# Turning gathered token tiles on VectorE instead of TensorE in the last stage of an attention and expert kernel

### Which function is being tuned?

```python
x = attention(q, k, v, bias)                      # [2304, 512]
for e in range(8):                                # one expert for each token
    mask = e_idx == e
    h = np.maximum(x[mask] @ w1[e], 0.0)
    out[mask] = gate_w[mask, None] * (h @ w2[e])
# the last stage, n_tokens 2304, d_model 512, d_ff 768
h = np.maximum(np.maximum(x @ w1, x @ w2), x @ w3)
return h @ w_out
```

### What was edited?

From block 1 on, each tile is gathered by four indirect DMAs, each of 128 rows of a quarter (128 columns, 512 bytes), so that VectorE's turning of 32x32 blocks leaves the tile turned whole. The rows of `moe2_w1`, `moe2_w2` and `moe2_w3` are reordered ahead of the launch to fit. A small table of rows and gates goes to DRAM and back, to have it by quarters. Block 0 is still turned by TensorE; ScalarE writes its scaled tiles to the buffers of block 1 in the new order, and the gathers of block 1 wait until these are turned. ScalarE scales the later tiles in four pieces.

```diff
+    for name in ("moe2_w1", "moe2_w2", "moe2_w3"):
+        weight = arrays[name]
+        arrays[name] = np.ascontiguousarray(weight.reshape(QUADRANTS, KD, HIDDEN, FF2).transpose(1, 0, 2, 3)).reshape(weight.shape)
...
+            sp.wait_ge(tables_made, ALL_MADE)
+            sp.dma_start(tables_dram, by_token[:].rearrange("p n t -> p (n t)")).then_inc(tables_sent, 16)
+            for t in range(TABLES_AT, SLOT_TILES):
+                if t == TABLES_AT + 1:
+                    sp.wait_ge(tables_sent, 16)
+                    for a in range(QUADRANTS):
+                        sp.dma_start(by_quarter[a * HIDDEN:(a + 1) * HIDDEN].rearrange("i g n t -> i g (n t)"),
+                                     tables_dram.rearrange("(g i) x -> i g x", i=HIDDEN)).then_inc(tables_back, 16)
+                store(t, t % 2)
...
                 for j in range(JT):
                     t, n = b * JT + j, b % 2 * JT + j
-                    if b >= 2:
-                        pool.wait_ge(y_turned, t - 2 * JT + 1)
-                    nc.gpsimd.indirect_dma_start(y_rows[n], None, result_dram[0:(m + 1) * P, :],
-                                                 bass.IndirectOffsetOnAxis(ap=row_table(t), axis=0))\
-                        .then_inc(gathered[b % 2], 16)
+                    if b:
+                        pool.wait_ge(y_turned, JT if b == 1 else t - 2 * JT + 1)
+                    if b == 0:
...
+                        continue
+                    quarters = result_dram[0:(m + 1) * P, :].rearrange("s (a e) -> (s a) e", a=QUADRANTS)
+                    for g in range(QUADRANTS):
+                        nc.gpsimd.indirect_dma_start(y_rows[n][:, g * P:(g + 1) * P], None, quarters,
+                                                     bass.IndirectOffsetOnAxis(ap=rows_of[:, g, t:t + 1], axis=0))\
+                            .then_inc(gathered[b % 2], 16)
...
             def scale(b):
-                act.wait_ge(gathered[b % 2], 16 * JT * (b // 2 + 1))
+                act.wait_ge(gathered[b % 2], 16 * JT * (QUADRANTS * (b // 2 + b % 2) + (b % 2 == 0)))
                 for j in range(JT):
                     t, n = b * JT + j, b % 2 * JT + j
-                    nc.scalar.activation(y_rows[n], y_rows[n], ACT.Copy, scale=gate_table(t)).then_inc(scaled, 1)
+                    if b == 0:
+                        nc.scalar.activation(y_rows[JT + j].rearrange("p (c a i) -> p a c i", a=QUADRANTS, c=KD),
+                                             y_rows[n].rearrange("p (a c i) -> p a c i", a=QUADRANTS, c=KD),
+                                             ACT.Copy, scale=by_token[:, 1, t:t + 1]).then_inc(scaled, 1)
+                        continue
+                    for g in range(QUADRANTS):
+                        part = y_rows[n][:, g * P:(g + 1) * P]
+                        last = nc.scalar.activation(part, part, ACT.Copy, scale=by_quarter[:, g, 1, t:t + 1])
+                    last.then_inc(scaled, 1)
...
                 last_hidden(b)
-                if b + 1 < BLOCKS:
-                    turn_y(b + 1, range(2))
-                    last_output(b, range(1))
-                    turn_y(b + 1, range(2, JT))
-                    last_output(b, range(1, JT))
-                else:
-                    last_output(b, range(JT))
+                last_output(b, range(JT))
...
             def yT_out(b):
                 for j in range(JT):
+                    t = b * JT + j
...
+                        turned_y = yT_ps[t % 2].rearrange("p (g c i) -> p c g i", g=QUADRANTS, c=KD)
+                        dve.wait_ge(scaled, t + 1)
+                        dve.wait_ge(yT_done, t - 1)
+                        nc.vector.transpose(yT_ps[t % 2], y_rows[b % 2 * JT + j]).then_inc(y_turned, 1)
```

More of the change, by code:

```diff
@@ L1064, in routing_constants @@
         "out_row": out_rows() - ID_SHIFT,
+        "quarter": np.arange(P)[:, None] // HIDDEN,
     }
@@ L1119, in build_moe @@
     numbers_dram = nc.inline_tensor(np.broadcast_to(np.arange(P, dtype=np.float16)[None, :, None], (P, P, T)).copy(), name="numbers").ap()
+    tables_dram = nc.dram_tensor("rows_and_gates", [P, 2 * T], F32).ap()
     with ExitStack() as ctx:
@@ L1155, in build_moe @@
         compact = kept("compact", [P, TC], I32)
-        out_row_of, slot_row_of = (kept(name, [P, TC], I32) for name in ("out_row_of", "slot_row_of"))
-        gate_of = kept("gate_of", [P, TC])
+        out_row_of = kept("out_row_of", [P, TC], I32)
+        by_token = kept("by_token", [P, 2, T])
+        by_quarter = kept("by_quarter", [P, QUADRANTS, 2, T])
+        rows_of = by_quarter[:, :, 0, :].bitcast(I32)
+        first_rows = kept("first_rows", [P, JT], I32)
         assert kept.end[0] <= inputs["const_at"] + 4 * inputs["at"]["ones"].stop
@@ L1210, in build_moe @@
         gathered = [sem(f"y_gathered{n}") for n in range(2)]
+        tables_sent, tables_back, rows_made = sem("tables_sent"), sem("tables_back"), sem("rows_by_quarter_made")
         scaled, y_turned, yT_near, yT_done = sem("y_scaled"), sem("y_turned"), sem("yT_near"), sem("yT_done")
@@ L1222, in build_moe @@
         INVERT_AT = X_ROWS
+        TABLES_AT, ALL_MADE, ROWS_AT = INVERT_AT + 4, 6, INVERT_AT + 6
+        assert TABLES_AT % 2 == 0
         def c(name):
@@ L1256, in results_until @@
             return min(b * JT + JT - 1 + E - 1 + JT, SLOT_TILES - 1) if b < BLOCKS - 1 else SLOT_TILES - 1
[L1258 to L1262, removed]
         def early_loads(sp, o_filled):
@@ L1279, in store @@
                 sp.dma_start(result_dram[bass.ds(t * P, P), :], y[r][:]).then_inc(stored[r], 16)
-            with sp.Fori(0, PAIRS_OF_TILES) as it:
+            with sp.Fori(0, TABLES_AT // 2) as it:
                 for r in range(2):
                     store(2 * it + r, r)
-            store(SLOT_TILES - 1, 0)
+            sp.wait_ge(tables_made, ALL_MADE)
[7 more added lines that the diff above has]
+                store(t, t % 2)
             sp.wait_ge(w1_done, HALF_LOADS * (E + 2))
@@ L1335, in y_gather @@
                     t, n = b * JT + j, b % 2 * JT + j
-                    if b >= 2:
-                        pool.wait_ge(y_turned, t - 2 * JT + 1)
-                    nc.gpsimd.indirect_dma_start(y_rows[n], None, result_dram[0:(m + 1) * P, :],
-                                                 bass.IndirectOffsetOnAxis(ap=row_table(t), axis=0))\
-                        .then_inc(gathered[b % 2], 16)
+                    if b:
+                        pool.wait_ge(y_turned, JT if b == 1 else t - 2 * JT + 1)
+                    if b == 0:
+                        nc.gpsimd.indirect_dma_start(y_rows[n], None, result_dram[0:(m + 1) * P, :],
+                                                     bass.IndirectOffsetOnAxis(ap=first_rows[:, t:t + 1], axis=0))\
+                            .then_inc(gathered[0], 16)
+                        continue
[4 more added lines that the diff above has]
+                            .then_inc(gathered[b % 2], 16)
             def put_out(b):
@@ L1347, in put_out @@
                                                  o[:, j, :], None).then_inc(out_stored[j], 16)
-            pool.wait_ge(tables_made, 3)
+            pool.wait_ge(tables_made, ALL_MADE)
             y_gather(0)
@@ L1352, in gpsimd_part @@
                 rests(E, part)
+            pool.wait_ge(rows_made, 1)
             y_gather(1)
@@ L1433, in scalar_part @@
             nears(E, 0, half_group(E, 1))
-            act.wait_ge(tables_made, 3)
+            act.wait_ge(tables_made, ALL_MADE)
             scale(0)
@@ L1440, in scalar_part @@
             nc.scalar.copy(wo[:, 0], ring[:, 0:KF2, :]).then_inc(wo_near, 1)
+            act.wait_ge(tables_back, 16 * QUADRANTS)
             for b in range(BLOCKS):
@@ L1538, in invert, with turn_first_y @@
                 last.then_inc(ways_summed, 1)
[L1540 to L1547, removed]
+            def turn_first_y():
+                for j in range(JT):
+                    pe.wait_ge(scaled, j + 1)
+                    if j < 2:
                         pe.wait_ge(x_T_done, SLOT_TILES - 1 + j)
[L1549 to L1552, removed]
                     else:
-                        pe.wait_ge(yT_done, b * JT)
+                        pe.wait_ge(tables_made, ALL_MADE)
                     for d in range(KD):
-                        last = nc.tensor.transpose(y_bank(b, j)[:, d * P:(d + 1) * P], y_rows[b % 2 * JT + j][:, d * P:(d + 1) * P],
-                                                   ident[:])
+                        last = nc.tensor.transpose(yT_ps[j][:, d * P:(d + 1) * P], y_rows[JT + j][:, d * P:(d + 1) * P], ident[:])
                     last.then_inc(y_turned, 1)
@@ L1609, in tensor_part @@
                 turn_hidden(t)
-            turn_y(0, range(JT))
+            turn_first_y()
             result(SLOT_TILES - 1, True)
@@ L1798, in inversion @@
```

(24 more changed lines are left out.)

### What does the profiler show before the change?

One profiled execution on the slowest core, in us unless ns is written; L12 is line 12 of the kernel. 1 busy time (PEld: TensorE's weight loads), 2 busy tenths in 40 slices (PEclk: granted clock), 3 DMA queues, 4 the chain that ended last, 5 costly groups with the idle time before them and its releaser, 6 DMA issues.

```text
span 943.4 us, 25032 instructions
## 1 busy us (share of the span) xinstructions
PE 883.6 (94%) x9803; PEld 757.7 (80%) x9803; DVE 540.2 (57%) x1008; ACT 342.1 (36%) x750; POOL 329.0 (35%) x346
## 2 busy tenths in 40 slices
PE   6877889989998799999999999999999999999998
PEld 3456667777777578888888888889999999999997
DVE  7986989999996764444444654454424142233231
ACT  7974767877775234220002231243010101111000
POOL 0237664324421598640003672776310202010100
PEclk9987999999999899999999999999999999999999
DMA  4779777887766786630002561563110102000001
GB/s 159 271 230 282 197 196 197 207 233 205 196 161 214 262 268 210 192 112 23 24 23 75 165 208 34 159 187 124 50 51 12 57 1 67 1 34 1 34 1 34
DMA packets 71611, 121.59 MB, mean 129 GB/s; under 512 B 26648, under 2 KB 30888, under 8 KB 69496
## 3 DMA queue, kind: packets, MB, share of 16 engines
q1 hardware_dynamic: 47336, 74.50, 27.2%
q10 hardware_dynamic: 18784, 30.56, 11.0%
q0 software_dynamic: 5424, 15.58, 5.0%
HBM read 93.71 MB, written 26.90 MB: 128 GB/s over the span
## 4 chain that ended last, share of the span: by engine, by line
PE 68%; DVE 11%; issue 7%; DMA 4%; POOL 4%; ACT 3%; SPq 1%; DVEq 1%; ACTq 1%; POOLq 0%
PE moe_banks L1573 24%; PE moe_banks L1528 13%; PE moe_banks L1494 13%; PE moe_banks L1590 8%; PE o_ps L675 4%; DVE hid L153 4%; DVE pT L787 3%; POOL slots L1302 3%; PE s_ps L639 2%; PE moe_banks L1512 2%; DVE probs L775 2%; DMA bias<-bias_table 1%; PE moe_banks L1476 1%; DMA bias_table<-staged 1%; DMA x_behind<-x_rows_by_tile,source 1%
## 5 line engine op out<-in xcount | busy, mean ns | idle before, releaser
L1302 POOL TENSOR_TENSOR slots<-x_tok,slots 128x512 fp32r<-128x512 f32 (+1 forms) x116 | 140.8, 1250 | 152.7 <-ACT slots L1393 152.5
L1573 PE MATMUL moe_banks<-yT,slots 128*128 128x384 f32 x1080 | 193.2, 334 | 0.0
L1573 PEld LDWEIGHTS moe_banks<-yT,slots 128*128 128x128 f32 x1080 | 187.9, 188 | 0.5
L1393 ACT CAST slots<-x_tok 128x512 fp32r<-128x512 f32 (+1 forms) x116 | 67.6, 602 | 242.9 <-PE moe_banks L1494 125.1
L1494 PE MATMUL moe_banks<-slots,xT 128*128 x600 | 144.9, 397 | 1.5 <-POOL slots L1302 0.9
L1528 PE MATMUL moe_banks<-slots,hT 128*128 x600 | 140.4, 390 | 1.0 <-POOL slots L1302 0.6
L829 ACT ACTIVATE probs<-probs,negmax 128x576 f32<-128x576 f32 x144 | 111.1, 772 | 61.2 <-DVE negmax L775 59.9
L1528 PEld LDWEIGHTS moe_banks<-slots,hT 128*128 128x128 f32 x600 | 112.5, 188 | 24.8 <-issue 1.6
L1494 PEld LDWEIGHTS moe_banks<-slots,xT 128*128 128x128 f32 x600 | 111.7, 190 | 25.0 <-issue 2.2
L775 DVE CUSTOM_DVE_ANT_0 probs<-s_ps,bias 128x576 f32<-128x576 f32 x144 | 103.4, 751 | 23.7 <-PE s_ps L639 14.4
L675 PE MATMUL o_ps<-pT,v_raw 32*64 32x160 f32 (+1 forms) x4608 | 98.6, 296 | 13.0 <-issue 6.0
(11 more groups left out here) (185 smaller groups left out, 1016.8 us busy)
## 6 DMA issues: line engine op xcount, KB each, us to landing
x_tok<-in_moe_w ACTq DMA_DIRECT2D x96, 256.0 KB, 3.1
v_raw<-in_v SPq DMA_DIRECT2D x64, 288.0 KB, 5.5
bias_table<-staged SPq DMA_DIRECT2D x36, 296.0 KB, 2.8
bias<-bias_table SPq DMA_DIRECT2D x32, 288.0 KB, 5.9
result_rows<-y SPq DMA_DIRECT2D x25, 256.0 KB, 2.0
q_raw<-in_q SPq DMA_DIRECT2D x16, 320.0 KB, 4.0
k_raw<-in_k SPq DMA_DIRECT2D x16, 288.0 KB, 3.1
x_tok<-in_moe_w ACTq DMA_DIRECT2D x24, 192.0 KB, 2.5
```

The source lines that it names most:

```text
L1302: nc.gpsimd.tensor_tensor(rest, raw(n, rows), near.bitcast(F32), ALU.subtract).then_inc(part_done(e, part)[0], 1)
L1393: nc.scalar.copy(near, raw(n, rows)).then_inc(near_done, 1)
L1573: last = nc.tensor.matmul(u_ps[m], final_weight(far, slots, m, d, a, f), yT[:, c, d, :], start=(d == 0 and k == 0), stop=(d == KD - 1 and ...
```

### How fast was the old version?

| What | Value |
|---|---|
| Median of three runs | 945.0 us (944.39 to 945.7) |
| The profiled execution's own time; its span | 945.19 us; 943.4 us |
| TensorE busy | 883.6 us, 94% of the span |
| VectorE, ScalarE, GpSimd busy | 540.2, 342.1, 329.0 us |
| Gathers of result rows, 560 to 760 us: median from issue to landing | 3.7 us |
| ScalarE, mean of one: scaling 128x512; copy out of PSUM 128x512, 128x256, 128x64 | 718; 588, 396, 213 ns |
| VectorE, mean of one: copy to `yT` 128x512; split to the rest | 686; 692 ns |
| VectorE, 32x32 turns in attention, 128x576 from and to SBUF | 756 ns |
| TensorE idle, 312 to 316 us, then granted clock from 316 to 318 us | 2.67 us; 0.59 |

### What was predicted before the run?

TensorE was taken to bound the last stage, running without a gap from 634 us. 945.0 less 6.55 (turns removed) plus 8.2 (wait) plus 1.5 (clock) gave 948.1 us; forecast 948 us, between 942.5 and 951.

### What happened to the run time?

New time over old: 1.0031, so close to no change.

The changed kernel is a little slower: the ratio of its time to that of the kernel before is 1.0031 (95% interval 1.0015 to 1.0046), which is 1.4 to 4.3 us of 945. The medians of seven runs each are 949.09 and 944.59 us. The profiled execution took 947.63 us, against 945.19 us; its span is 945.8 us, against 943.4 us. The quotient of the two medians is 1.0048, just above the interval, and that of the two spans 1.0025; all of them say slower, by a few tenths of a per cent.

The account below looks back on a forecast made before the run.

Parts of the forecast that it names:

- The gain: Last stage, five blocks: turns of y (0.87 and 0.44 us each) leave TensorE's chain, saving 5 × 1.31 = 6.55 us.
- VectorE's turns: Later blocks: VectorE's turns, an estimated 0.7 us per tile, fit beside the 12.3 us of the second product.
- The wait in block 0: Block 0: twelve gathers delay scaling to about 666.8 us and the fourth hidden slice's copy behind it; TensorE waits 8.2 us.
- The clock: Block 0, after TensorE's idle stretch: clock granted at half for some 5 us, about half of them busy; 1.5 us added.
- The sum: Whole kernel: 945.0 - 6.55 + 8.2 + 1.5 = 948.1 us.
- The other side: Block 1's gathers issue and land in well under half the time, scaling done before 659 us: about 938.5 us; faster 0.22.

### Why was the prediction right?

It forecast 948 us, slightly slower, by a gain on TensorE's path and a larger loss in one block; the ratio of 1.0031 puts the kernel 1.4 to 4.3 us above the one before, and the forecast was 3 us. The mechanism is the one that the runs show. That the sum came out so close is partly luck: the wait was put 1.15 us too high and the cost of the clock 0.95 us too low.

**Main cause.** Twelve gathers of quarters, where there had been three of whole rows, come too late for block 1's scaling, which stands ahead of the copy of hidden slice 3 in ScalarE's order. TensorE waits 7.05 us for that copy in block 0, then loses 2.45 us at half clock, and this outweighs the turns that it no longer does. With nothing but the scaling moved behind the copies, the kernel took 0.9944 (0.9926 to 0.9962) times the time of the kernel before, instead of 1.0031. With three gathers of whole rows for block 1, in the unmoved order, it took 0.9955 (0.9941 to 0.9969).

**The gain** was put at 6.55 us, five times the 0.87 and 0.44 us of turns in TensorE's chain. In the changed kernel these pieces are gone from all five blocks. A whole block lost a little more than they took. In the chain of the kernel before two blocks start at

```profile
685.31 37.47 PE moe_banks L1573 x216
...
736.42 37.47 PE moe_banks L1573 x216
```

and so lie 51.11 us apart; in the changed kernel they start at 693.17 and 742.92 us, 49.75 us apart. That is 1.36 us a block and not 1.31, 6.8 us in five. With the scaling moved behind the copies the span fell from 943.4 to 936.7 us, by 6.7 us, but this agrees with 6.8 only because two differences cancel: in that profile block 0 began 0.8 us earlier than in the kernel before, and a wait of 0.6 us that is left in it made its first product some 0.85 us longer. The timed ratio of that kernel is a gain of 3.6 to 7.0 us.

**VectorE's turns** were said to fit beside the second product, at an estimated 0.7 us each. They take 0.716 us, and the three tiles of block 1 are ready 4.4 us before TensorE needs them.

**The wait in block 0** was put at 8.2 us; it was 7.05 us. The last gather was issued at 659.21 us (forecast 659.1). It landed after 2.48 us, where the prediction took the 3.7 us of whole rows from before: 1.2 us too much, the larger part of what was mis-sized. The twelve scalings took 3.61 us, forecast 12 × 0.33 = 4.0, another 0.35 us too much. Some 0.4 us went the other way: TensorE was idle from 658.90 us and not from 659.1, and each step started a few hundredths of a microsecond behind the one ahead of it. Which of the two new burdens counts was then tested: with whole rows for block 1 but twelve scalings the wait fell to 0.99 us; with twelve gathers but three scalings it was still 4.81 us.

**The clock** was put at 1.5 us. The 72 matmuls after the wait took 14.94 us where a third of an undisturbed product takes 12.49, so it was 2.45 us. The granted clock was 0.50 from before TensorE's restart at 665.95 us to about 670.7 us. With 28 matmuls that nobody reads in place of the wait the clock held 1.00, and the 72 needed 12.71 us. So the cause named was right and its size low by 1 us. The size came from a stretch of the kernel before that was read as half clock for some 5 us, about half of them busy. The windows at its two ends (us, TensorE busy, granted clock, DMA share, GB/s) make it longer:

```profile
316.00:318.00 2.00, 1.37 (x6) 0.59 0.97 353
...
322.00:324.00 2.00, 2.00 (x8) 0.70 0.76 242
```

In the four microseconds between them the clock was 0.50 throughout, with TensorE busy for 2.28 us. By these clocks it was at half from about 316.4 to 323.2 us, with some 4.5 us of work in it. At half clock half of this time is lost, 2.2 us (an estimate from these windows), close to what was measured.

**The sum** was 8.2 + 1.5 = 9.7 us of loss against 6.55 us of gain. In the profiles it is 7.05 + 2.45 = 9.5 us of loss against 6.8 us of gain, +2.7 us; block 0 began 0.26 us earlier in the changed kernel's profile, and the spans differ by 2.4 us.

**The other side**, gathers so small that they issue and land in half the time, was half there: landing fell from a median of 3.7 us to 2.5, but an issue still takes GpSimd 0.94 us and the next follows 1.25 us after it, for a quarter of a row as for a whole one. Twelve in a row therefore take 15 us.

### What carries over to other kernels?

When work moves off the bounding engine, look at what the move does to the feeding of the first block, where nothing runs ahead yet: a split that is hidden in the steady state can stand in the open once. Count the instructions that are issued one after another, not their bytes, and read the order of every engine between the late data and the engine that bounds: here a scaling that waited held back a copy that could have run. Moving that one scaling was worth about 8 us, more than the 6.8 us that the change takes off TensorE.

### What did the runs show of the hardware?

**A short wait cost no clock, two longer ones about the same.** After 0.99 us of idle time TensorE's clock stayed at 1.00, and the next 72 matmuls took 12.76 us. After 4.81 and 7.05 us it was at 0.50 on restart, and they took 15.22 and 14.94 us: the longer wait did not cost more clock. In the kernel before, TensorE had 2.67 us of idle time and started again at 315.85 us; there the clock fell to half only at about 316.4 us, with the engine already at work. The Trainium skill's "TensorE: Matmul & The Clock Gate", section "What's actually happening", says that the default state is the throttled one and that activity releases it. The traces agree: with the wait filled by matmuls the clock was 1.00 throughout.

**A quarter of the bytes does not land in a quarter of the time.** Behind 662 us, where no weights are loaded any more, gathers of 128 rows of 512 bytes landed in a median of 2.5 us after their issue began, those of 2,048 bytes in 3.5 us. (The three whole-row gathers of block 1, issued while `w_out` was loading, took a median of 7.0 us in the kernel before.) The Trainium skill's "DMA: Bandwidth & Descriptors", section "Anatomy of one DMA — SWDGE (gpsimd) path", puts about 2 us of each transfer down as fixed. The two medians agree: a line through them, an estimate from only two sizes, starts at about 2.2 us.

**VectorE's cast beside GpSimd's subtraction ends when that ends.** The cast of 128x384 takes 0.36 us by itself. In the timeline of the kernel with the scaling behind the copies it lasts as long as GpSimd's instruction on `w_out`:

```profile
659.07 7.12 DVE L1868 CAST u<-best 128x384 fp32r<-128x384 f32 x1
659.11 6.85 POOL L1378 TENSOR_TENSOR wo<-x_tok,wo 128x3072 fp32r<-128x3072 f32 x1
```

And in the timeline of the kernel before:

```profile
656.60 6.82 POOL L1357 TENSOR_TENSOR wo<-x_tok,wo 128x3072 fp32r<-128x3072 f32 x1 [7.96 <-ACT wo L1440]
...
659.49 0.55 DVE L1829 TENSOR_TENSOR best<-best,moe_banks 128x384 f32<-128x384 f32 x1
660.08 3.56 DVE L1833 CAST u<-best 128x384 fp32r<-128x384 f32 x1
```

In both the cast ends 0.2 us after GpSimd's instruction, whenever it began; so it does with whole rows for block 1 (1.86 us) and with three scalings (1.76 us). In the changed kernel GpSimd's instruction ends at 666.85 us, ahead of the cast, which takes 0.36 us:

```profile
660.17 6.68 POOL L1378 TENSOR_TENSOR wo<-x_tok,wo 128x3072 fp32r<-128x3072 f32 x1
...
667.11 0.36 DVE L1866 CAST u<-best 128x384 fp32r<-128x384 f32 x1
```

VectorE as a whole does not stand still: its maximum out of PSUM takes the usual 0.55 us beside GpSimd's instruction. In the first of the pairs the long cast is what leaves TensorE the wait of 0.6 us that is still in the chain. The Trainium skill's "SBUF — State Buffer", section "SBUF: two separate sides", tells of a port pair that GpSimd shares with some of VectorE's operations under an exclusive lock, held for a whole instruction by the one that starts first. The second pair of lines agrees with it, and in the first the two starts lie 0.04 us apart, too near to read an order from them. No run here took the GpSimd instruction away alone, so that cause is argued and not shown.
